# Seven-product form for x2 @ w2_in in six of eight pairs, with streamed weights and kept g

### What is the reference?

```python
def _attn_ref(q, k, v, tau):            # B, N, C = 2, 6016, 256
    qn = q / (np.linalg.norm(q, axis=1, keepdims=True) + 1e-06)
    kn = k / (np.linalg.norm(k, axis=1, keepdims=True) + 1e-06)
    s = kn.transpose(0, 2, 1) @ qn / tau
    s = s - s.max(-1, keepdims=True)
    a = np.exp(s)
    a /= a.sum(-1, keepdims=True) + 1e-09
    return v @ a

def _moe_ref(x, w_gate, w_val, w_out):  # 12032 rows, 256 -> 1536 -> 256
    gate = 1.0 / (1.0 + np.exp(-(x @ w_gate)))
    return gate * (x @ w_val) @ w_out

def _moe2_ref(x, w_in, w_out):          # 12032 rows, 256 -> 2048 -> 256
    h = x @ w_in
    g = h - np.tanh(h)
    return g @ w_out

def reference(...):
    return _moe2_ref(_moe_ref(_attn_ref(q, k, v, tau), ...), ...)
```

### What does the change do?

x2 @ w2_in is now made for both subs of a tile at once, as a 2x2 block product (two halves of the contraction, two column blocks of the weights, two subs). Pairs 0 and 1 of a tile keep the eight plain products (`P_plain`), pairs 2 to 7 take the seven-product form. For that, x2 gets four block sums with their halves (`sum_x2`, `hi_of_x2_t`, `lo_of_x2_t`), the weights of pairs 2 to 7 get theirs once, in the first tile, and all weights of this product are streamed through the ring, which has five slots instead of four; w2_in no longer stays in SBUF. One step makes h for both subs, so g of the second sub is kept in SBUF (`g_kept`), and its eight output steps come behind those of the first sub without h products between them. The first gate product of the next tile (the seam) is made around output step 10 instead of around steps 14 and 15. The first two block sums of g go from VectorE to GpSimd for the first sub, and so do the low halves of its g; g goes to SBUF instead of staying in PSUM. The block sums of the next tile's v go from VectorE to GpSimd, and the low halves of v and its sums (`lo_of_vt`, 1024, 1024, 1024 and 512 columns a partition) are made in front of pairs 0 to 3. The core of the diff, in the order constants, GpSimd, ScalarE, VectorE, TensorE:

```diff
-    SLOTS = 4
+    SLOTS = 5
     G2_SLOTS = 3
+    PLAIN = 2
+    SUMMED = PAIRS - PLAIN
+    SEAM_AT = PAIRS + 2
...
+    ring_order = []
+    for t in range(TILES):
+        if t:
+            ring_order.append(("v", t, 0))
+            for p in range(1, U_PAIRS):
+                ring_order += [("g", t, p), ("v", t, p)]
+        for m in range(PAIRS):
+            ring_order.append(("P", t, m))
+            if m >= 2:
+                ring_order.append(("O", t, m - 2))
+        for i in range(PAIRS - 2, BOTH):
+            if i == SEAM_AT and t < TILES - 1:
+                ring_order.append(("g", t + 1, 0))
+            ring_order.append(("O", t, i))
...
+            def first_t_of(t, m, w):
+                half = w // 2
+                flat = g_source(t, m)
+                pool.wait_ge(g_made, g_place(t, m, C_))
+                if m >= 2:
+                    pool.wait_ge(t_lo_made, BOTH * t + m - 1)
+                    pool.wait_ge(t_hi_made, BOTH * t + m - 1)
+                else:
+                    pool.wait_ge(x2_t_lo, 4 * (t + 1))
+                    pool.wait_ge(x2_t_hi, 4 * (t + 1))
+                g11 = flat[:, W - w:W - half].unsqueeze(1).broadcast_to([P, 2, half])
+                g12_g21 = flat[:, W - half:W + half].rearrange("p (o c) -> p o c", o=2)
+                pool.tensor_tensor(t_sums[m % 2][:, 0:2, 0:half], g11, g12_g21, ALU.subtract
+                                   ).then_inc(t_first_pool, 1)
+            def lo_of_g(t, m, w):
+                half = w // 2
+                singles = g_source(t, m)[:, W - half:W + w].rearrange("p (o c) -> p o c", o=3)
+                pool.wait_ge(p_hi_made, BOTH * t + m + 1)
+                pool.tensor_tensor(pair_part(m, LO)[:, G12:G22 + 1, half_tail(half)], singles,
+                                   pair_part(m, HI)[:, G12:G22 + 1, half_tail(half)].bitcast(F32),
+                                   ALU.subtract).then_inc(p_lo_pool, 1)
             def lo_of_t(t, k, w):
                 half = w // 2
                 hi, lo = pair_part(k, HI), pair_part(k, LO)
+                pool.wait_ge(t_hi_made, BOTH * t + k + 1)
+                pool.tensor_tensor(lo[:, T1:T4 + 1, half_tail(half)], t_sums[k % 2][:, :, 0:half],
+                                   hi[:, T1:T4 + 1, half_tail(half)].bitcast(F32), ALU.subtract
+                                   ).then_inc(t_lo_made, 1)
...
             def both_subs(t, w, nxt):
+                lo_of_x2_t(t, 0, w)
+                lo_of_x2_t(t, 1, w)
+                lo_of_x2_t(t, 2, w)
+                lo_of_x2_t(t, 3, w)
+                if nxt:
+                    lo_of_vt(t, 0)
+                for m in range(1, PAIRS):
+                    first_t_of(t, m - 1, w)
+                    lo_of_g(t, m - 1, w)
+                    lo_of_t(t, m - 1, w)
+                    if nxt and m in VT_AT:
+                        lo_of_vt(t, VT_AT.index(m))
+                first_t_of(t, PAIRS - 1, w)
+                lo_of_g(t, PAIRS - 1, w)
+                lo_of_t(t, PAIRS - 1, w)
+                for k in range(PAIRS, BOTH):
                     lo_of_t(t, k, w)
...
+            def hold_p(t, m, w):
+                n = sub_p(t, m)
+                if m == PLAIN:
+                    summed, before = val_summed, 4 * pair_no(t, U_PAIRS - 1) if t else None
+                else:
+                    summed, before = p_summed, 4 * (n - 1)
+                hold_a(p_steps, p_copied, n, w, summed, before)
+                hold_d(p_steps, p_copied, n, w, summed, before)
...
+            def both_subs(t, w, nxt, fold=False):
+                split_x2(t, w)
+                tanh_of(t, 0, A_, w, nxt)
+                keep_v12(t, w)
+                tanh_of(t, 0, C_, w, nxt)
+                hi_of_x2_t(t, 0, w)
+                tanh_of(t, 0, D_, w, nxt)
+                hi_of_x2_t(t, 1, w)
+                tanh_of(t, 0, B_, w, nxt)
+                hi_of_x2_t(t, 2, w)
+                if t == 0:
+                    split_att_t(1, x2_acc[0])
+                tanh_of(t, 1, A_, w, nxt)
+                hi_of_x2_t(t, 3, w)
                 if nxt:
...
+                    hi_of_vt(t, 0)
+                tanh_of(t, 1, C_, w, nxt)
+                hi_of_g(t, 0, w, fold)
+                tanh_of(t, 1, D_, w, nxt)
+                if nxt:
+                    hi_of_vt(t, 1)
+                tanh_of(t, 1, B_, w, nxt)
+                hi_of_t(t, 0, w)
+                for m in range(PLAIN, PAIRS):
+                    hold_p(t, m, w)
+                    hi_of_g(t, m - 1, w, fold)
+                    tanh_of(t, m, A_, w, nxt)
+                    hi_of_t(t, m - 1, w)
+                    if nxt and m in VT_AT:
+                        hi_of_vt(t, VT_AT.index(m))
+                    tanh_of(t, m, D_, w, nxt)
+                    tanh_of(t, m, B_, w, nxt)
+                    tanh_of(t, m, C_, w, nxt)
+                hi_of_g(t, PAIRS - 1, w)
+                hi_of_t(t, PAIRS - 1, w)
+                for k in (PAIRS, PAIRS + 1):
+                    hi_of_g(t, k, w)
+                    hi_of_t(t, k, w)
+                for n in range(4):
+                    copy_m(t, 0, w, n)
+                for k in range(PAIRS + 2, BOTH):
+                    hi_of_g(t, k, w)
+                    if nxt and k == SEAM_AT + 1:
+                        hold_seam_gate(t, nxt)
+                    hi_of_t(t, k, w)
+                    if nxt and k == SEAM_AT + 4:
+                        sigmas(pair_no(t + 1, 0), 0, nxt, t)
...
+            def add_to_d(u_steps, copied, summed, n, w, other_summed, other_done, d_first, m6=M6):
                 cut = slice(0, w)
                 u2 = held[:, HELD_U2, cut]
...
                 dve.wait_ge(u_steps, PRODUCTS * n + m6)
                 dve.wait_ge(copied, 2 * n + 1)
...
                 dve.tensor_tensor(u2, up[B_][:, cut], held[:, HELD_A, cut], ALU.add
                                   ).then_inc(summed, 1)
                 dve.wait_ge(copied, 2 * n + 2)
-                dve.wait_ge(summed, done + 1)
+                dve.wait_ge(summed, 4 * n + 1)
                 if d_first:
                     dve.tensor_tensor(up[D_][:, cut], up[D_][:, cut], u2, ALU.add
                                       ).then_inc(summed, 1)
...
+            def add_to_c(u_steps, summed, n, w, d_first):
+                cut = slice(0, w)
+                u2 = held[:, HELD_U2, cut]
                 dve.wait_ge(u_steps, PRODUCTS * n + M7)
                 dve.tensor_tensor(up[C_][:, cut], up[C_][:, cut], u2, ALU.add).then_inc(summed, 1)
...
+                dve.wait_ge(summed, 4 * n + (3 if d_first else 2))
                 dve.tensor_tensor(up[B_][:, cut], up[C_][:, cut], held[:, HELD_D, cut], ALU.add
                                   ).then_inc(summed, 1)
...
+            def g_of(t, m, i, w):
+                dest = g_dest(m, i, w)
+                dve.wait_ge(tanh_made, g_place(t, m, i))
+                dve.tensor_tensor(dest, up[i][:, 0:w], dest, ALU.subtract).then_inc(g_made, 1)
+            def first_t_of(t, k, w):
+                half, flat, m = w // 2, g_source(t, k), k - PAIRS
+                dve.wait_ge(g_made, g_place(t, m, B_))
+                dve.wait_ge(t_lo_made, BOTH * t + k - 1)
+                dve.wait_ge(t_hi_made, BOTH * t + k - 1)
+                g11 = flat[:, W - w:W - half].unsqueeze(1).broadcast_to([P, 2, half])
+                g12_g21 = flat[:, W - half:W + half].rearrange("p (o c) -> p o c", o=2)
+                dve.tensor_tensor(t_sums[k % 2][:, 0:2, 0:half], g11, g12_g21, ALU.subtract
+                                  ).then_inc(t_first_dve, 1)
+            def second_t_of(t, k, w):
+                half, flat = w // 2, g_source(t, k)
+                t1, t2, t4 = (t_sums[k % 2][:, n, 0:half] for n in (0, 2, 3))
+                if k < PAIRS:
+                    dve.wait_ge(t_first_pool, PAIRS * t + k + 1)
+                else:
+                    dve.wait_ge(t_first_dve, PAIRS * (t - 1) + k + 1)
+                dve.tensor_tensor(t2, flat[:, W:W + half], t1, ALU.subtract
+                                  ).then_inc(t_second_made, 1)
+                dve.wait_ge(t_second_made, BOTH * t + k + 1)
+                dve.tensor_tensor(t4, t2, flat[:, W + half:W + w], ALU.subtract
                                   ).then_inc(t_sums_made, 1)
...
+            def both_subs(t, w, nxt, fold=False):
+                for n in range(4):
+                    lo_of_x2(t, n, w)
+                g_of(t, 0, A_, w)
+                sum_x2(t, 0, w, fold)
+                g_of(t, 0, C_, w)
+                sum_x2(t, 1, w, fold)
+                g_of(t, 0, D_, w)
+                sum_x2(t, 2, w, fold)
+                g_of(t, 0, B_, w)
+                sum_x2(t, 3, w, fold)
+                if t == 0:
+                    split_att_t(1, x2_acc[0])
+                g_of(t, 1, A_, w)
+                g_of(t, 1, C_, w)
+                g_of(t, 1, D_, w)
+                second_t_of(t, 0, w)
```

(137 more changed lines are left out.)

898 lines of the change are left out of this document (462 added, 436 removed).

### Where does the old version spend its time?

The page is one execution under the profiler, slowest core; times in us unless marked ns, Lnnn a source line. Parts: engine busy times, 40 slices in busy tenths (PEclk is TensorE's granted clock), DMA queues, the critical chain, the costliest instruction groups (busy, mean ns, idle before and its releaser), DMA issues.

```text
span 2195.3 us, 33637 instructions
## 1 busy us (share of the span) xinstructions
PE 2185.5 (100%) x11680; PEld 1912.0 (87%) x11680; DVE 1542.1 (70%) x2933; ACT 1284.6 (59%) x2344; POOL 1168.0 (53%) x978
## 2 busy tenths in 40 slices
PE   9999999999999999999999999999999999999998
PEld 8888988888888898899998898888888888889998
DVE  6869865865875776686686586586586677578566
ACT  5645664665665565566565465466466456556555
POOL 1675654564564464465365365356356446446435
PEclk9999999999999999999999999999999999999999
DMA  9868575476376357457557457446536636635645
GB/s 340 296 213 302 183 231 194 141 227 214 129 228 221 127 173 229 161 179 226 198 196 214 181 173 231 163 149 211 190 135 203 197 133 207 201 124 178 241 141 155
DMA packets 275721, 430.03 MB, mean 196 GB/s; under 512 B 199392, under 2 KB 206816, under 8 KB 275552
## 3 DMA queue, kind: packets, MB, share of 16 engines
q1 hardware_dynamic: 267712, 398.81, 55.4%
q0 software_dynamic: 5264, 27.27, 3.3%
q10 hardware_dynamic: 2576, 1.80, 0.3%
HBM read 382.99 MB, written 44.83 MB: 195 GB/s over the span
## 4 chain that ended last, share of the span: by engine, by line
PE 99%; DMA 0%; SPq 0%; DVE 0%; issue 0%; ACT 0%; DVEq 0%
PE up L1652 54%; PE x_acc L1652 21%; PE acc L1652 19%; PE x_acc L1678 4%; SPq L418 0%; DMA ring<-u_records 0%; DMA qk_in<-in_k 0%; PE acc L1703 0%; DVE out_sb L1499 0%; ACT m_copy_a L1199 0%; PE x_acc L1711 0%; PE acc L1711 0%; PE x_acc L1687 0%; PE acc L1687 0%; DVE m_copy_b L1511 0%
## 5 line engine op out<-in xcount | busy, mean ns | idle before, releaser
L756 POOL TENSOR_TENSOR g<-t_sums,g 128x512 fp32r<-128x512 f32 (+1 forms) x384 | 502.4, 1325 | 369.8 <-ACT g L1053 369.6
L746 POOL TENSOR_TENSOR g_lo<-func_out,g_hi 128x512 fp32r<-128x512 f32 (+1 forms) x253 | 313.5, 1269 | 552.9 <-ACT g_hi L988 552.9
L1652 PE MATMUL up<-vt_hi,ring 128*128 128x512 f32 (+1 forms) x1848 | 561.9, 385 | 0.0
L1652 PEld LDWEIGHTS up<-vt_hi,ring 128*128 128x128 f32 x1848 | 347.1, 188 | 62.5
L1652 PE MATMUL up<-vt_lo,ring 128*128 128x512 f32 (+1 forms) x924 | 356.9, 386 | 0.4 <-DMA ring<-u_records 0.3
L1372 DVE TENSOR_TENSOR held<-up,held 128x512 f32<-128x512 f32 (+1 forms) x132 | 89.7, 679 | 352.9 <-PE up L1652 352.9
L1053 ACT ACTIVATE g<-t_sums 128x512 fp32r<-128x512 f32 (+1 forms) x384 | 237.9, 620 | 159.2 <-DVE t_sums L1456 158.9
L1652 PE MATMUL x_acc<-g,ring 128*128 128x256 f32 (+1 forms) x2280 | 303.0, 282 | 0.0
L1652 PE MATMUL up<-x_lo,in_w_hi 128*128 128x512 f32 (+1 forms) x768 | 297.8, 388 | 0.0
L1652 PE MATMUL up<-x_hi,in_w_lo 128*128 128x512 f32 (+1 forms) x768 | 297.3, 387 | 0.0
L1652 PE MATMUL up<-x_hi,in_w_hi 128*128 128x512 f32 (+1 forms) x768 | 295.9, 385 | 0.0
(11 more groups left out here) (264 smaller groups left out, 3636.9 us busy)
## 6 DMA issues: line engine op xcount, KB each, us to landing
ring<-w_sums SPq DMA_DIRECT2D x192, 896.0 KB, 4.6
ring<-u_records SPq DMA_DIRECT2D x132, 896.0 KB, 6.0
d_ring<-d_records SPq DMA_DIRECT2D x70, 512.0 KB, 6.4
qk_in<-in_q SPq DMA_DIRECT2D x29, 384.0 KB, 4.3
u_records<-g POOLq DMA_DIRECT2D x12, 896.0 KB, 10.6
out_rows<-out_sb SPq DMA_DIRECT2D x160, 64.0 KB, 2.0
qk_in<-in_k SPq DMA_DIRECT2D x26, 384.0 KB, 5.3
v_in<-in_v SPq DMA_DIRECT2D x144, 64.0 KB, 2.4
```

Of the source, the lines that this page charges most:

```text
L746: pool.tensor_tensor(g1_lo[:, i, tail(w)], func_out[:, i, 0:w], g1_hi[:, i, tail(w)].bitcast(F32), ALU.subtract).then_inc(g_lo_made, 2 if ...
L756: pool.tensor_tensor(lo[:, cut, half_tail(half)], t_sums[:, first - T1:first - T1 + 2, 0:half], hi[:, cut, half_tail(half)].bitcast(F32), ...
L1652: mm = pe.matmul(psum, a, b, start=start and n == 0, stop=stop and n == 2, skip_group_check=shared_bank)
```

### How fast was the old version?

| what | value |
|---|---|
| time, median of 3 runs | 2198.18 us (2196.03 to 2199.86) |
| span of the profiled execution | 2195.3 us |
| PE busy | 2185.5 us (100%) |
| DVE busy | 1542.1 us (70%) |
| ACT busy | 1284.6 us (59%) |
| POOL busy | 1168.0 us (53%) |
| chain that ended last | PE 99% |
| ring loads | 192 from w_sums, 132 from u_records, 896 KB each, 4.6 and 6.0 us to landing |
| data moved | 430.03 MB, mean 196 GB/s |

### What did the forecast say?

TensorE was taken to bound the kernel before. Waits of 4.8 + 8 + 4 = 17 us a tile, taken as 14, against 4.0 gained gave +10 x 12 = 120 us, 2318 us; predicted 2315 us, range 2185 to 2375.

### Did it help?

The kernel now needs 21.2% more time.

| what | before | after |
|---|---|---|
| time, median | 2197.88 us (4 runs) | 2665.11 us (4 runs, 2664.1 to 2667.12) |
| ratio after to before | | 1.2123, 95% interval 1.2105 to 1.2140 |
| span of the profiled execution | 2195.3 us | 2663.5 us |
| PE busy | 2185.5 us | 2287.7 us |
| span less PE busy | 9.8 us | 375.8 us |

A forecast was written before the change was run, and what follows sets the result against it.

The forecast's parts named there:

- The gain: TensorE, six pairs a tile: 18 matmuls of 0.222 us removed, 4.0 us a tile, 47 us over twelve tiles.
- Direction and places: Whole kernel: slower at chance 0.82, with TensorE waiting within h steps, at the start and at the turn to bare output steps.
- The second sums of g: VectorE, within an h step before M4: two operations put at 2 x 0.41 us, 0.82 in all.
- The h steps: Before M4: VectorE's sums ready after 5.8 us, TensorE there after 5.1; about 0.8 us lost, six times a tile.
- The start: Pair 2 of a tile: bank B some 3 us late, then VectorE's finish of the pair another 5 us late.
- GpSimd's halves: GpSimd at the start, before VectorE may finish pair 2: halves put at 3.7 us.
- The turn: Change to bare output steps: chain of tanh, g, GpSimd's sum and low halves costs 3 to 5 us a tile.
- The bare output steps: Output steps without h products: low half of the sums 2.4 us against a step of 2.45; no separate loss counted.
- The discount: Sum of a tile's waits: 17 us cut to 14, as a late start hides part of the later ones.

### Why the prediction failed: the direction held, the size did not

The kernel took 2665.1 us where 2315 were forecast and 2197.9 were measured before. Of the 468 us that the profiled execution grew by, 366 are time in which TensorE had no matmul (375.8 against 9.8), and 102 are longer busy time: 47 less for the removed matmuls, 149 more for the rest. **The main cause is GpSimd's low halves of g and its sums: they hold VectorE's operations whose inputs both lie in SBUF, and they come late themselves.** With these halves cut to 32 columns the kernel took 2398.0 us, 267 less (one run).

- **The gain.** The prediction took 18 matmuls of 0.222 us a tile, 47 us in all, off TensorE. The matmuls are gone (11680 to 11464), and no run brings that gain to the surface.
- **Direction and places: held.** It forecast that TensorE, busy throughout before, would stand in front of M4, the last product of each h step, would wait at the start of each tile's stage for a PSUM bank (B) and for M4 of pair 2, and would wait again at the turn to bare output steps (those without h products in front of them). The changed kernel's waits lie there.
- **The step that failed: durations taken from another surrounding.** The second sums of g were put at 2 x 0.41 us, from operations that had an input in PSUM. The change put g in SBUF, so that both inputs lie there. The first of the two then took 1.7 us on average in the odd pairs (1.6 in the even ones), the second 0.42. On the timeline it ends 0.29 us behind the GpSimd instruction that runs when it starts, whereas additions with an input in PSUM run beside GpSimd in 0.70 us. With nothing changed but the place of that input (PSUM in place of SBUF, for pairs 1 to 7 of the first sub) the operation took 0.42 us in the middle of a GpSimd instruction, TensorE's wait in front of M4 fell from 1.62 to 0.58 us, and the kernel took 2564.4 us instead of 2665.1. These 101 us are what a run shows of the holding alone; the rest of the 267 us mixes it with GpSimd's own lateness.
- The Trainium skill, "SBUF — State Buffer", section "Who interferes with whom", states that a VectorE instruction with two SBUF inputs contends with a GpSimd instruction that reads SBUF, that one with a single SBUF input does not, that the shared ports are an exclusive lock, and that the order of issue decides who blocks. The trace agrees on each: 0.42 us against 1.45 to 2.04 us for one size, the end tied to GpSimd's end, 0.70 us undisturbed with an input in PSUM, and in the other order a GpSimd low half that started under a running VectorE operation and took 3.07 us in place of 2.41.
- **The h steps.** One was to lose 0.8 us and lost 1.6 in waits. With the one input in PSUM it lost 0.6, so the forecast chain was right but for the held operation.
- **The start: right in size, in part by luck.** It was to lose 3 + 5 = 8 us and lost 3.8 + 4.7 = 8.5 in tile 1. But the operation in each of the two chains stood for 2.0 us, not 0.41: with its input in PSUM the second wait was 3.1 us. And GpSimd's halves, put at 3.7 us, are 1.9 + 2.4 = 4.3 us by the prediction's own lengths (4.2 measured).
- **The turn.** It was to lose 3 to 5 us and lost 7.8. GpSimd's chain, which the prediction described, accounts for 3.8 of them, again with a held operation in it: with the first sub's sums reading PSUM it was 2.1 us. The other 4.0 us are a wait that the prediction did not see: ScalarE's copies of the first sub's results (43.2 us over the span) stand in ScalarE's order behind the high halves for output step 9, which stand behind VectorE. VectorE was then held twice, for 2.70 and 2.84 us in place of 0.95 and 0.69. The order alone costs much of this, as with GpSimd's halves cut short the copies still cost 31.3 us.
- **The bare output steps.** The prediction put their loss at nothing; they lost 5.7 us in waits. It set GpSimd's low half (2.4 us) against TensorE's step (2.45) and did not add up VectorE, whose four operations are some 2.5 us a step when undisturbed (0.69 + 2 x 0.42 + 0.95). One of them, a sum of g, stood for 2.47 us in place of 0.42 beside GpSimd's low half, VectorE was busy for 98% of the time, and a step took 4.4 us.
- **The discount.** It took 14 us for a sum of 17 us a tile, since a late start would hide later waits. It did not: tile 1 lost 30 us in waits. When a shorter start was tried (GpSimd's low halves of the next tile's v cut to 32 columns), the waits up to the end of pair 2 fell from 8.5 to 6.0 us and the later ones of the tile stayed as they were. Each term is a chain of its own that begins anew with the next hand-over.
- **The clock was left out.** Behind waits of 3.8 and 4.7 us TensorE runs at 1.2 GHz for some microseconds, and its busy time is 149 us above what the remaining matmuls should take (2287.7 against 2138). This looks like a third of the loss and is not. With extra matmuls in the long waits the granted clock rose from 0.943 to 0.990, but the kernel took 2632.0 us, only 33 us less: where VectorE and GpSimd set the pace, slow matmuls mostly use up time in which TensorE would have waited.
- **Order matters too, but less than it seems.** With the second sums behind the additions the wait of 146 us vanished, but the time fell only by 86 us to 2578.9, since g stood behind the same stretched operation and released the banks later. With GpSimd's low halves of v cut short alone the kernel took 2615.8 us, 49 less; the wait for bank B fell from 3.8 to 1.7 us in tile 1, the one in front of M4 of pair 2 only from 4.7 to 4.3.
- **How far this goes.** GpSimd's low halves cut short (of g, its sums and v's), the sums in the better order and the copies earlier, all at once, gave 2326.5 us. That is 339 us of the 467 lost, and still 6% above before. Some 120 us without a matmul remain, at hand-overs between ScalarE, VectorE and GpSimd. That they cost so much because the h products no longer lie between the second sub's output steps, which leaves 2.45 us a step for the whole chain, is a reading that was not tested, and some 20 to 40 us of TensorE's busy time there are not assigned to a cause.

### What carries over to other kernels?

A change that moves an operand from PSUM to SBUF can change the duration of an operation whose size stays the same: before taking a duration from the rows, look whether both inputs lie in SBUF and whether GpSimd works at that time (here 0.42 us became 1.7). The kernel before had one such operation in this stage, and it took 1.41 us for 512 columns where those with an input in PSUM took 0.7. Where TensorE is full and the other engines are at 50 to 70%, a saving of 2% of matmuls is smaller than one late hand-over per step, so follow each chain of waits once with the durations that it will have, and do not discount one wait for another before a trace shows it (here the sum of 17 us a tile was too low, not too high). When a busy engine's clock falls behind long waits, its longer busy time is not all loss: test how much of it would only have been waiting.

### What did the runs show of the hardware?

- A VectorE operation with two SBUF inputs, started while GpSimd works on SBUF, seems to do all of its work behind GpSimd's instruction: it ended 0.29 us behind it with 256 columns, 0.54 with 512 and 0.82 with 768, each time some 0.14 us less than its undisturbed 0.42, 0.69 and 0.95 us.
- In the h steps the next VectorE operation of the same kind took its usual 0.425 us, since GpSimd was then idle: its next instruction hung on these very sums. So the first of a pair pays (1.7 us), the second does not.
- Low halves on GpSimd kept their length where they had started first: 1.84 us for 768 columns in the changed kernel, 1.85 us beside a VectorE that did not contend. One that started while a held VectorE operation was still to run took 3.07 us in place of 2.41.
- The granted clock had two levels in the windows where TensorE worked throughout, 1.00 and 0.50, apart from those in which it changed. Waits of 1.6 us between stretches of work left it at 1.00, those of 3.8 and 4.7 us did not. Waits of 3.1 us came out both ways: at the turn in the changed kernel TensorE then worked at 0.50, at pair 2 with the operand in PSUM it stayed at 1.00.
